# Normalising the attention probabilities on VectorE, and another order of the first phases

### What does this kernel compute?

```python
scores = scale * np.matmul(q, k.transpose(0, 1, 3, 2))
scores = np.where(mask, scores, -1000000000.0)       # block_i >= block_j
scores = scores - np.max(scores, axis=-1, keepdims=True)
attn = np.exp(scores)
attn = attn / (np.sum(attn, axis=-1, keepdims=True) + 1e-09)
x = np.matmul(attn, v)                                # 2304 tokens x 512
h = x @ w_in                                          # 512 x 2048
g = np.where(h >= 1, h, np.where(h <= -1, 0.0, (h + 1) ** 2 / 4))
x = g @ w_out                                         # 2048 x 512
...                                                   # soft mixture of 8 experts, 32 slots
```

### What does the change do?

The normalising goes from GpSimd to VectorE in all 44 later phases. There each block is one operation for both heads (and for both pairs in the first phases), with the inverse broadcast along the keys. The maxima of the four later two-pair phases use the same grouping. The scores of phase 4 come one tick later, behind the products with v of phase 3, its exponentials of both heads come in that same tick, and one more turn goes ahead of the row sums. GpSimd keeps the split of four weights and the selection matrices.

```diff
-            SC.append(a if k < 0 else M0 - 2 if k == 0 else M0 - 3 + (4 * k if k < 8 else 32 + (k - 8) * 121 // 35))
+            SC.append(a if k < 0 else M0 - 1 if k == 0 else M0 - 3 + (4 * k if k < 8 else 32 + (k - 8) * 121 // 35))
...
-                exps_at.setdefault(SC[a] if early(a) else SC[a] + 1 + hd, []).append((a, hd))
+                exps_at.setdefault(SC[a] if a <= PRO_PHASES else SC[a] + 1 + hd, []).append((a, hd))
...
+        paired = lambda a: PHASE[a][-1][3] == (0, 1, 2)
```

On TensorE the products with v of phase 3 go ahead of the scores of phase 4:

```diff
+                if t == M0 - 1:
+                    times_v(pv_at[t])
                 if t in scores_at:
                     scores(scores_at[t])
...
-                if t in pv_at and t != PRO_PHASES:
+                if t in pv_at and t not in (PRO_PHASES, M0 - 1):
                     times_v(pv_at[t])
```

On ScalarE:

```diff
+                if t == M0 - 1:
+                    copy_x(pv_at[t])
                 for a, hd in exps_at.get(t, []):
                     exps(a, hd)
-                if t in pv_at:
+                if t in pv_at and t != M0 - 1:
                     copy_x(pv_at[t])
```

On VectorE:

```diff
+            def normalise(a):
+                s = a % 2
+                dve.wait_ge(s_inv, INVERTED(a))
+                if not paired(a):
+                    for n, (m, b, c0) in enumerate(ITEMS[a]):
+                        v_ = prob_of(a)[:, :, c0:c0 + keys_of(b)]
+                        by = inv[:, s, :, n].unsqueeze(2).to_broadcast([P, 2, keys_of(b)])
+                        dve.tensor_tensor(v_, v_, by, ALU.mult).then_inc(s_norm, 1)
+                    return
+                for n in range(BOTH):
+                    v_ = both(prob_of(a)[:, :, :], n)
+                    by = blocks_of(inv, s)[:, :, :, n].unsqueeze(3).to_broadcast([P, 2, 2, keys_of(n)])
+                    dve.tensor_tensor(v_, v_, by, ALU.mult).then_inc(s_norm, 1)
...
-                if t in scores_at:
+                if t in scores_at and t != M0 - 1:
                     maxima(scores_at[t])
-                if t == PRO_PHASES - 1:
+                if t in turn_at and t in (PRO_PHASES - 1, PRO_PHASES):
                     turn(turn_at[t])
                 if t in sums_at:
                     sums(sums_at[t])
-                if t in turn_at and t != PRO_PHASES - 1:
+                    normalise(sums_at[t])
+                if t in turn_at and t not in (PRO_PHASES - 1, PRO_PHASES):
                     turn(turn_at[t])
                 if t in pv_at:
                     split_x(pv_at[t])
+                if t == M0 - 1:
+                    maxima(scores_at[t])
```

On GpSimd:

```diff
-            def normalise(a):
-                s = a % 2
-                pool.wait_ge(s_inv, INVERTED(a))
-                for hd in range(2):
-                    for n, (m, b, c0) in enumerate(ITEMS[a]):
-                        v_ = prob_of(a)[:, hd, c0:c0 + keys_of(b)]
-                        pool.tensor_scalar(v_, v_, inv[:, s, hd, n:n + 1], 1.0, ALU.mult, ALU.mult).then_inc(s_norm, 1)
...
-                if t in sums_at and not early(sums_at[t]):
-                    normalise(sums_at[t])
```

More of the change, by code:

```diff
@@ L334, in build @@
         BOTH = 3
-        assert all(bs == (0, 1, 2) for parts in PHASE[:PRO_PHASES] for _, _, _, bs in parts)
-        OWN = counted((a, n) for a in range(PHASES) for n in range(BOTH if early(a) else NB[a]))
-        ALL_OWN = lambda a: OWN[a, (BOTH if early(a) else NB[a]) - 1]
+        paired = lambda a: PHASE[a][-1][3] == (0, 1, 2)
+        assert all(paired(a) for a in range(PRO_PHASES))
+        OWN = counted((a, n) for a in range(PHASES) for n in range(BOTH if paired(a) else NB[a]))
+        ALL_OWN = lambda a: OWN[a, (BOTH if paired(a) else NB[a]) - 1]
         OTHER = lambda a: 4 * (a + 1 - PRO_PHASES)
@@ L342, in build @@
         ALL_EXPED = lambda a, hd=1: EXPED[a, hd, NB[a] - 1]
-        NORMED = counted((a, n) for a in range(PHASES) for n in range(BOTH if early(a) else 2 * NB[a]))
-        ALL_NORMED = lambda a: NORMED[a, (BOTH if early(a) else 2 * NB[a]) - 1]
+        NORMED = counted((a, n) for a in range(PHASES) for n in range(BOTH if paired(a) else NB[a]))
+        ALL_NORMED = lambda a: NORMED[a, (BOTH if paired(a) else NB[a]) - 1]
         XMAX = lambda a: bank[:, bank_of["scores", a, 0], 448:448 + 2 * MAX_NB]
@@ L1011, in maxima @@
                 dve.wait_ge(s_scores, SCORED(a))
-                if early(a):
+                if paired(a):
                     for n in range(BOTH):
@@ L1015, in maxima @@
                                           ALU.max, negate=True).then_inc(s_own, 1)
+                else:
+                    for n, (m, b, c0) in enumerate(ITEMS[a]):
+                        dve.tensor_reduce(own[:, s, :, n], bank[:, b0:b0 + 2, c0:c0 + keys_of(b)], AX.X,
+                                          ALU.max, negate=True).then_inc(s_own, 1)
+                if early(a):
                     dve.wait_ge(s_xmax, a + 1)
@@ L1022, in maxima @@
                     return
-                for n, (m, b, c0) in enumerate(ITEMS[a]):
-                    dve.tensor_reduce(own[:, s, :, n], bank[:, b0:b0 + 2, c0:c0 + keys_of(b)], AX.X,
-                                      ALU.max, negate=True).then_inc(s_own, 1)
                 dve.wait_ge(s_own, ALL_OWN(a))
@@ L1048, in sums @@
                     dve.reciprocal(inv[:, s, :, :], inv[:, s, :, :]).then_inc(s_inv, 1)
[L1049 to L1053, removed]
                     return
```

### What does the profiler show before the change?

How to read it: one execution, slowest core, us unless ns; L and a number is a source line. 1 busy time by engine, 2 the same in 40 slices (tenths; PEclk the granted TensorE clock), 3 DMA queues, 4 the chain that set the end, 5 groups by cost and what they waited for, 6 DMA issues and landing times.

```text
span 665.0 us, 20095 instructions
## 1 busy us (share of the span) xinstructions
PE 612.6 (92%) x8189; PEld 494.0 (74%) x8189; DVE 436.0 (66%) x1260; ACT 275.6 (41%) x913; POOL 141.1 (21%) x297
## 2 busy tenths in 40 slices
PE   4667988989999999999999999999999999999972
PEld 3556777778888888787878778788888988984331
DVE  3847788858778787777686768677785444334223
ACT  5646655434544445433435433343443332230112
POOL 0335341623131332221211212121231000000000
PEclk9989899989999999999999999999999999998998
DMA  8684366575353592336463264652341799685958
GB/s 268 203 238 147 114 193 229 217 272 191 117 199 114 185 311 74 124 101 211 159 216 97 90 188 149 201 184 62 110 154 65 276 425 411 254 323 234 395 213 284
DMA packets 41196, 132.97 MB, mean 200 GB/s; under 512 B 5392, under 2 KB 11536, under 8 KB 39440
## 3 DMA queue, kind: packets, MB, share of 16 engines
q1 hardware_dynamic: 40352, 130.37, 57.3%
q10 hardware_dynamic: 752, 1.31, 0.6%
HBM read 118.55 MB, written 13.11 MB: 198 GB/s over the span
## 4 chain that ended last, share of the span: by engine, by line
PE 86%; DMA 4%; issue 3%; DVE 2%; ACT 2%; SPq 1%; ACTq 0%
PE banks L678 11%; PE banks L700 11%; PE banks L680 10%; PE banks L702 10%; PE banks L679 10%; PE banks L701 10%; PE banks L654 9%; PE banks L622 7%; DMA w_sb<-w 2%; PE banks L771 2%; ACT prob L904 1%; DMA v_sb<-v 1%; PE banks L717 1%; PE banks L758 1%; PE banks L728 1%
## 5 line engine op out<-in xcount | busy, mean ns | idle before, releaser
L1280 POOL TENSOR_SCALAR prob<-prob,inv 128x224 f32<-128x224 f32 (+7 forms) x240 | 120.6, 521 | 328.9 <-DVE inv L1065 328.9
L678 PE MATMUL banks<-x_hi,w_hi 128*128 128x384 f32 x384 | 135.8, 354 | 2.1 <-issue 1.4
L680 PE MATMUL banks<-x_hi,w_lo 128*128 128x384 f32 x384 | 129.9, 338 | 0.0
L679 PE MATMUL banks<-x_lo,w_hi 128*128 128x384 f32 x384 | 129.7, 338 | 0.0
L1090 DVE SCALAR_TENSOR_TENSOR g_full<-g_a 128x384 f32<-128x384 f32 x96 | 54.4, 567 | 100.3 <-ACT g_a L926 99.8
L700 PE MATMUL banks<-w_hi,g_hi 128*128 128x512 f32 x288 | 118.0, 410 | 1.9 <-issue 1.8
L926 ACT ACTIVATE g_a<-banks,small 128x384 f32<-128x384 f32 x96 | 55.9, 582 | 145.5 <-PE banks L680 145.5
L904 ACT ACTIVATE prob<-banks,shift 128x224 f32<-128x224 f32 (+8 forms) x264 | 102.2, 405 | 32.0 <-DVE shift L1034 25.4
L702 PE MATMUL banks<-w_hi,g_lo 128*128 128x512 f32 x288 | 115.0, 399 | 0.0
L701 PE MATMUL banks<-w_lo,g_hi 128*128 128x512 f32 x288 | 114.6, 398 | 0.0
L654 PEld LDWEIGHTS banks<-prob_t,v_sb 64*64 64x64 f32 x3328 | 59.9, 139 | 34.3 <-issue 31.1
(11 more groups left out here) (113 smaller groups left out, 607.1 us busy)
## 6 DMA issues: line engine op xcount, KB each, us to landing
w_lo<-w_scr SPq DMA_DIRECT2D x40, 512.0 KB, 3.2
w_hi<-w_scr SPq DMA_DIRECT2D x40, 512.0 KB, 4.5
w_sb<-w SPq DMA_DIRECT2D x7, 2048.0 KB, 12.2
qk_sb<-qk SPq DMA_DIRECT2D x32, 384.0 KB, 5.2
w_sb<-w SPq DMA_DIRECT2D x21, 512.0 KB, 9.0
v_sb<-v SPq DMA_DIRECT2D x48, 192.0 KB, 4.4
v_sb<-v SPq DMA_DIRECT2D x32, 288.0 KB, 4.4
w_raw<-w_mlp SPq DMA_DIRECT2D x16, 512.0 KB, 6.0
```

What stands on the lines that cost most here:

```text
L678: pe.matmul(o, wh, xh, start=(c == 0), stop=False)
L679: pe.matmul(o, wh, xl, start=False, stop=False)
L680: mm = pe.matmul(o, wl, xh, start=False, stop=(c == DC - 1))
L1280: pool.tensor_scalar(v_, v_, inv[:, s, hd, n:n + 1], 1.0, ALU.mult, ALU.mult).then_inc(s_norm, 1)
```

### How long did it take before?

| what | number |
|---|---|
| time, median of 3 | 662.6 us |
| profiled execution: time / span | 666.3 us / 665.0 us |
| TensorE busy | 612.6 us (92%) |
| VectorE busy | 436.0 us (66%) |
| ScalarE busy | 275.6 us (41%) |
| GpSimd busy | 141.1 us (21%), 120.6 us of it normalising (240 operations, mean 521 ns) |
| TensorE idle before the products with v, waiting on no transfer ("issue") | 14.3 us in 10 stretches |
| TensorE idle before the first MLP step | 1.4 us |
| VectorE's wait for GpSimd before the turn at 54.94 us | 2.2 us |
| four copies of maxima on VectorE (`other<-own`), beside GpSimd at 74.72 us / without it at 142.29 us | 0.98 us / 0.75 us |
| mean granted TensorE clock | 0.985 |

### What was predicted before the run?

The prediction took VectorE, in a loop with ScalarE, to set the pace between 55 and 120 us and TensorE from about 150 us on; +5, -1.5 and +1 us gave +4.5 us, with 0 to +3 us behind 180 us: 667 us, range 660 to 674.

### Faster or slower?

The edit cost 2.7% of the run time.

The kernel got slower: 681.58 us (median of 4, 680.35 to 687.05) against 663.79 us (median of 4, 661.93 to 666.12), a ratio of 1.0271 with a 95% interval of 1.0229 to 1.0312, or 17.8 us. The forecast was slower, at 667 us, with 674 us as the upper end of the range.

What follows compares the result with a forecast made beforehand.

Steps and rivals of the forecast that it cites:

- a sum of +4.5 us: Whole kernel: the terms before 180 us summed to +4.5 us; behind 180 us 0 to +3 us was set down.
- The loop between VectorE and ScalarE up to the 16th step: Between 55 and 120 us: normalising in VectorE's loop adds about 1 us per period, over some five periods, +5 us.
- Durations: Normalising on VectorE: 1.26 us per early two-pair phase, 1.4 us per later phase; four small operations 0.75 instead of 1.0 us.
- The start: First phases: VectorE's wait for GpSimd goes, about -1.5 us; both exponentials now stand before the first gate, +1 us.
- still under TensorE, with two steps of slack: 0 to +3 us: Behind 180 us: VectorE's busy time rises from 47.6 to 56 of 60 us, below TensorE's, costing 0 to +3 us.
- The strongest way to the other side: Waits for the turn, 14.3 us in all, were GpSimd's more than VectorE's and go: 657 us; chance of faster 0.18.

### Why was the prediction right in its direction and too small?

**The main cause.** Normalising on VectorE costs its time on the paths that TensorE waits on. With the new order of the first phases alone the kernel took 665.9 us against 665.4 before; with normalising on VectorE alone, 680.29; and with the changed kernel's normalising operations cut from a median of 588 ns to 158 ns and all else kept, 665.4 us: the loss was gone. The prediction named this cause, work put into VectorE's queue, for the first 120 us, and got the size wrong: a sum of +4.5 us where 17.8 were measured, since it expected next to nothing of this cause behind 180 us.

**The loop between VectorE and ScalarE up to the 16th step: right.** The prediction said that the normalising would lengthen each period by about 1 us, +5 us in all, and that the 1.75 us wait for ScalarE's copy would not take it up. One period went from 12.19 to 12.91 us with the wait still 1.75 us, and between the gates of MLP steps 4 and 16 (their starts on ScalarE) the trace grew by 5.5 us. Up to step 14 that was 4.0 us, or 0.8 us per two steps; the last 1.5 came at step 15, behind a TensorE wait of 2.0 us with the lower clock after it, for which the prediction had no term, so that the sum came this close is in part luck. With GpSimd normalising the first eight threaded phases alone, it shrank there by 0.5 us.

**Durations: right.** 1.10 us from start to end of a two-pair phase's normalising were measured (1.26 forecast), 1.29 to 1.30 us per later phase (1.4 forecast), and the four small copies of the maxima fell from 0.98 to 0.75 us where GpSimd no longer worked beside them.

**The start: small, and not settled.** -1.5 us for the wait for GpSimd that goes and +1 us for the new order were set down, and the gate of step 4 came 2.5 us later in the trace; but the new order alone made no difference in the times (3.1 us later at step 4 in its own trace), so no part of the loss is shown to come from it.

**The step that failed** is "still under TensorE, with two steps of slack: 0 to +3 us", for all that lies behind 180 us; the sum of +4.5 us counted it as nothing. From step 16 to step 95 the trace grew by 12.4 us, 12.1 of them behind 180 us, the largest part of the loss. The step compared sums: VectorE at 56 of 60 us, less than TensorE. VectorE was even less busy than that, 52.7 us of 60 from 180 to 240 us, and 343.5 of 450 (76%) from 150 to 600 us, and still the loss came. The slack of two steps is that of the products with the gate's result. It does not hold for VectorE's work at the end of a unit: the copy of the MLP's output out of a bank that the next product writes, the copies and totals that give a bank to the next phase's products with v, the low part of x. TensorE waits for these at once. The change put 1.3 us of work that nobody needs for two ticks in front of them in VectorE's queue: the wait for the MLP's output at 165 us grew from 0.2 to 1.5 us, the one for a unit's total at 404 us from 1.4 to 2.7, and all of TensorE's waits from 150 to 600 us from 2.6 to 10.7 us (a wait of 2.3 us left out that the kernel before has as well, just ahead of 150 us). With the same normalising moved to the end of its tick, behind those copies, VectorE was as busy (344.5 us), TensorE's waits fell to 4.5 us, the trace lost 3.4 us from step 17 on where the change lost 13.4, and the kernel took 674.02 us (ratio 1.0123, 1.0063 to 1.0183). So the place in the queue is shown for about half of the loss in the time; the rest lies partly up to step 16 (+3.8 us in that trace) and is otherwise not accounted for.

**The clock.** The prediction had no term for it. After the longest wait (2.7 us at 404 us) the granted clock fell from 2.4 to 1.2 GHz, and matmuls of 384 columns started 0.32 us apart instead of 0.17 for some 4 us; wait and clock together made one step (from gate to gate) 4.1 us longer than before in the profiled execution, 1.4 of them the longer wait. The Trainium skill, on its page "TensorE: Matmul & The Clock Gate", in the section on the HAM clock gate, says that the clock has these two levels and is set by how busy TensorE has been recently; the two spacings agree with the levels. Waits of 2.3, 1.5 and 1.1 us in the same trace (at 151, 165 and 260 us) were not followed by the lower level, nor was the one of 2.2 us for the unit's total with normalising last in its tick; with both repairs at once, one of 1.4 us (at 351 us) was. The length of the wait alone did not decide it.

**The strongest way to the other side** (657 us, if the waits for the turn were GpSimd's more than VectorE's) did not come. VectorE's waits for GpSimd, 6.1 us in all, are gone in the trace, but TensorE's waits before the products with v went only from 14.3 to 13.3 us.

**What stays open.** With both repairs at once, GpSimd for the first eight phases and the end of the tick for the others, 671.71 us were measured (ratio 1.0102, 1.0034 to 1.0169), not the 664 to 669 that the two parts let expect. In its trace -0.5 us are left between steps 4 and 16, but 5.5 us from step 17 on (2.4 of them at a wait that is not VectorE's) and 4.3 us ahead of step 4; one trace does not show how much of that is chance.

### What carries over to other kernels?

On an engine that is busy 76% of the time, work added to its queue can still cost its full length wherever the bottleneck waits for what stands behind it (here 47 us more work on VectorE cost 17.8 us): ask not whether its sum stays under the bottleneck's, but which of its operations the bottleneck waits for at once, and what will stand in front of those. Work that has slack goes behind them in the same tick; here the move took the waits from 10.7 to 4.5 us, and about half of the loss, with no less work. An engine that looks idle and slow (GpSimd took 4.2 to 5.4 us for a two-pair phase where VectorE takes 1.1) is worth its place when its result is not needed sooner.

### What did the runs show of the hardware?

- VectorE was slowed while GpSimd subtracted two tensors. In the changed kernel VectorE's `g_lo` took 1.12 us at 48.01 us, with GpSimd's `w_lo` running from 45.27 us on, against 0.55 us elsewhere, and the longest of the operations below (minimum, median, maximum in ns) took 1077 ns while GpSimd ran its `w_lo` from 27.08 to 33 us:

```profile
L1081 DVE TENSOR_TENSOR prob<-prob,inv x18: 291/418/552, 13.4 to 89.0; 128x128 f32<-128x128 f32 x6, 128x256 f32<-128x256 f32 x6, 128x384 f32<-128x384 f32 x6
L1081 DVE TENSOR_TENSOR prob_early<-prob_early,inv x6: 292/484/1077, 23.5 to 29.4; 128x128 f32<-128x128 f32 x2, 128x256 f32<-128x256 f32 x2, 128x384 f32<-128x384 f32 x2
```

  The same forms took at most 552 ns without it. The Trainium skill, "SBUF — State Buffer", section "Who interferes with whom", says that a VectorE instruction with two inputs in SBUF contends with a GpSimd instruction that reads SBUF. Both of these have two such inputs, and the doubled times agree. GpSimd's normalising, with one tensor, cost VectorE less: the four small copies of the maxima took 0.98 us beside it at 74.72 us in the kernel before, 1.94 us beside the subtraction at 50.16 us in the changed one, and 0.75 us with GpSimd idle. Freeing VectorE of that was no visible gain in the time: with GpSimd not normalising and VectorE's operations cut short, the kernel took the 665.4 us of the kernel before.
- The longest "issue" of the profile before the products with v was by the program a wait for a semaphore of VectorE, on a chain whose last link (0.22 us long) ended 0.10 us before TensorE went on. Not every such row is one: in all traces TensorE stands for 0.2 to 1.6 us between the 112th and the 113th of 128 products with v of one group (at 361 us in the changed kernel, 0.18 us), and the program has no semaphore there.
